# Attention scores computed one tile ahead, in 64x64 quadrants, beside a squared-ReLU layer

**Profile.** One profiled execution on the slowest core, in us unless ns is written; L12 is line 12 of the kernel. 1 busy time (PEld: TensorE's weight loads), 2 busy tenths in 40 slices (PEclk: granted clock), 3 DMA queues, 4 the chain that ended last, 5 costly groups with the idle time before them and its releaser, 6 DMA issues.

```text
span 726.4 us, 12213 instructions
## 1 busy us (share of the span) xinstructions
PE 717.2 (99%) x4480; PEld 601.6 (83%) x4480; DVE 397.3 (55%) x666; ACT 277.2 (38%) x442; POOL 213.3 (29%) x194
## 2 busy tenths in 40 slices
PE   8999999999999999999999999999999999999997
PEld 6887788778888788877877888888899999999997
DVE  6575564444444345434534344366766666666663
ACT  2553344222322224222422234353544444444443
POOL 7644442544045514444155201000111111111110
PEclk9999999999999999999999999999999999999999
DMA  8625551232203420222223120030000000000000
GB/s 227 194 71 146 157 146 51 66 88 77 77 0 100 116 76 11 76 76 79 73 62 81 31 79 0 1 97 20 12 23 23 22 22 22 22 22 22 22 22 33
DMA packets 30634, 46.18 MB, mean 64 GB/s; under 512 B 3216, under 2 KB 22288, under 8 KB 30608
## 3 DMA queue, kind: packets, MB, share of 16 engines
q1 hardware_dynamic: 28736, 40.91, 19.5%
q10 hardware_dynamic: 1872, 4.92, 2.4%
HBM read 37.16 MB, written 8.65 MB: 63 GB/s over the span
## 4 chain that ended last, share of the span: by engine, by line
PE 95%; DVE 1%; ACT 1%; issue 0%; POOL 0%; POOLq 0%
PE ps L820 17%; PE ps L822 16%; PE ps L821 16%; PE ps L941 13%; PE ps L980 9%; PE ps L984 5%; PE ps L839 3%; PE ps L967 3%; PE ps L878 2%; PE ps L883 2%; PE ps L815 2%; PE ps L812 2%; PE ps L811 2%; PE ps L850 2%; PE ps L827 1%; PE ps L860 0%
## 5 line engine op out<-in xcount | busy, mean ns | idle before, releaser
L520 ACT ACTIVATE relu<-ps 128x512 f32<-128x512 f32 x96 | 57.3, 596 | 181.8 <-PE ps L822 175.3
L695 DVE SCALAR_TENSOR_TENSOR ps<-ps,relu 128x512 f32<-128x512 f32 x96 | 67.2, 700 | 97.6 <-ACT relu L520 97.6
L386 POOL TENSOR_TENSOR attn<-ident,ruk 128x512 f32<-128x512 f32 x42 | 43.0, 1046 | 224.3 <-DVE ruk L659 221.4
L820 PE MATMUL ps<-xT_hi,win_hi 128*128 128x512 f32 x270 | 105.0, 389 | 0.0
L821 PE MATMUL ps<-xT_lo,win_hi 128*128 128x512 f32 x270 | 105.0, 389 | 0.0
L822 PE MATMUL ps<-xT_hi,win_lo 128*128 128x512 f32 x270 | 105.0, 389 | 0.0
L820 PE MATMUL ps<-g_hi,wout_hi 128*128 128x512 f32 x252 | 102.4, 406 | 0.0
L822 PE MATMUL ps<-g_hi,wout_lo 128*128 128x512 f32 x252 | 98.5, 391 | 0.0
L821 PE MATMUL ps<-g_lo,wout_hi 128*128 128x512 f32 x252 | 98.4, 391 | 0.0
L436 POOL TENSOR_TENSOR rstd<-var,minus_half 128x1 f32<-128x1 f32 x24 | 13.2, 551 | 238.2 <-DVE var L751 238.2
L941 PE MATMUL ps<-win_hi,xs 128*128 128x512 f32 x288 | 83.0, 396 | 0.0
(11 more groups left out here) (147 smaller groups left out, 1192.6 us busy)
## 6 DMA issues: line engine op xcount, KB each, us to landing
rkv<-tok SPq DMA_DIRECT2D x20, 576.0 KB, 5.2
rkT<-rk SPq DMA_DIRECT2D x44, 192.0 KB, 3.4
out<-rkv SPq DMA_DIRECT2D x24, 192.0 KB, 1.9
x_heads<-y_heads SPq DMA_DIRECT2D x40, 96.0 KB, 4.3
xT<-x_heads SPq DMA_DIRECT2D x20, 192.0 KB, 2.5
x2T<-w_in ACTq DMA_DIRECT2D x6, 384.0 KB, 3.6
x2T<-w_out ACTq DMA_DIRECT2D x6, 384.0 KB, 3.3
rkT<-w_in SPq DMA_DIRECT2D x3, 512.0 KB, 3.8
```

Source lines behind the costliest of these rows:

```text
L386: nc.gpsimd.tensor_tensor(attn_of(i, j)[half], ident[:].unsqueeze(1).to_broadcast([P, PAIRS, C]), sums[:, half].unsqueeze(2).to_broadcast( ...
L520: nc.scalar.activation(relu[:], ps[:, HB0 + f % 2], ACT.Relu).then_inc(relu_done, 1)
L695: nc.vector.scalar_tensor_tensor(out=square, in0=square, scalar=0.0, in1=relu[:], op0=ALU.max, op1=ALU.mult).then_inc(square_done, 1)
L820: nc.tensor.matmul(out_ap, w_hi, x_hi, start=first, stop=False)
```

**Starting point.**

| | before |
|---|---|
| median of 3 runs | 728.18 us (727.24 to 728.2) |
| profiled execution, its own time | 728.16 us |
| its span in the profile | 726.4 us |
| granted TensorE clock over the span | 1.00 |
| steady spacing of the wide 128x512 fp32r matmuls | 0.227 us from start to start |
| mask of one half (DVE, line 650, 44 of them) | 745 ns |
| diagonal of one half (POOL, line 386, 42) | 1046 ns |
| r/k scaling of a tile (POOL, line 404, 20) | 2390 ns |
| busy TensorE, 0 to 40 us | 35.88 us |
| busy TensorE, 40 to 420 us, in five stretches | all of it |

**Task.**

```python
for t in range(S):                       # attention, per batch and head
    cur = outer(u * k[t], v[t])
    y[t] = r[t] @ (state + cur)
    state = w[:, None] * state + outer(k[t], v[t])
x  = y as (3072, 384)                    # tokens x heads*dims
h  = maximum(x @ w_in, 0)                # 384 -> 2048
x2 = (h * h) @ w_out                     # 2048 -> 384
h2 = x2 @ w_in2                          # 384 -> 1024
s  = h2 * softmax(h2)
out = layernorm(s) * g_ln @ w_out2       # 1024 -> 384
```

**Patch.** Scores are no longer at slots of their own. Those of tile i+1 are issued right behind the outputs of tile i, at slots 3, 6, 9 and 12; those of the first tile in the loop are issued at slot 0 of the first block. Each score matrix is made of matmuls with 64 key columns: one of 64x128 and one of 64x64, the block under the diagonal being left out (in the early tiles both are 64x128). Heads 4 to 7 have the two halves of their keys swapped on the partitions, so four neighbouring matmuls lie in the four quadrants of the array; the rows of k and v and the tables for mask and diagonal are swapped in the same way, and rows are loaded with three transfers instead of one. One half of the scores goes to bank 7, the other to one of the two hidden banks. The state's addition goes to bank 5. VectorE now writes the diagonal, after the mask, in place of GpSimd. The last tiles' state updates are left out, and the last attention block is peeled from the loop.

```diff
+def banks_of(i, j):   # after the early tiles
+    ... else (7, HB0 + j % 2)
+def added_of(i, j):
+    return ps[:, 7, 0:PAIRS * D] if early(i) else ps[:, 5, 2 * C:2 * C + PAIRS * D]

 # SyncE
+def load_rows(i, j, a0, a1, loaded):
+    mine = rkv_of(i, j)
+    rows = tok[bass.ds(i, 1)].rearrange("a p (w n) -> (a p) w n", n=DM)[:, a0:a1]
+    sp.dma_start(mine[:, a0:a1, 0:DM // 2], rows[:, :, 0:DM // 2]).then_inc(loaded, 16)
+    for half in range(2):
+        sp.dma_start(mine[half * HALF:(half + 1) * HALF, a0:a1, DM // 2:],
+                     rows[(1 - half) * HALF:(2 - half) * HALF, :, DM // 2:]).then_inc(loaded, 16)

 # GpSimd: prepare() no longer calls diagonal(); POOL_SETUP 7 -> 12

 # VectorE
+def mask_ahead(i, j):
+    dve.wait_ge(scores_done, i + 1)
+    dve.sem_inc(mask_begun, 1)
+    for half in (1, 0):
+        last = nc.vector.copy_predicated(pairs(attn_of(i, j)[half]), by_pair(causal[:].bitcast(I32)), ...)
+        if half:
+            last.then_inc(borrowed_free, 1)
+def diagonal(i, j):
+    dve.wait_ge(ruk_summed, i + 1)
...
+        nc.vector.copy_predicated(pairs(attn_of(i, j)[half]), by_pair(places[:].bitcast(I32)), ...).then_inc(masked, 1)
 def block_of(g, attention, weights=False, last=False):
...
+        if attention and weights and f == 1:
+            attend(J, 0)
+        if attention and f - 1 in SLOTS:            # SLOTS = (3, 6, 9, 12)
+            if not (last and j == J - 1):
+                mask_ahead(i + 1, (j + 1) % J)
+            if not last:
+                update_state(i, j)
+            if not (last and j == J - 1):
+                sum_ruk(i + 1, (j + 1) % J)
+                diagonal(i + 1, (j + 1) % J)

 # TensorE
+def score_blocks(mine, banks, whole):
+    for low in range(PAIRS // 2):
+        for block in range(2):
+            for q in (low, low + PAIRS // 2):
+                c = block if q < PAIRS // 2 else 1 - block
+                for half in range(2):
+                    rows, at = slice(half * HB, half * HB + D), q * C + block * HALF
+                    first = q * C if whole else at
+                    last = nc.tensor.matmul(ps[c * HB:(c + 1) * HB, banks[half], first:(q + 1) * C],
+                                            mine[rows, 1, at:at + HALF], mine[rows, 0, first:(q + 1) * C],
+                                            start=True, stop=True, skip_group_check=True)
+    return last
 def outputs(i, j, g, f, last):
     pe.wait_ge(state_ready, ...)
     pe.wait_ge(masked, 2 * i + 2)
+    pe.wait_ge(y_copied, i)                      # not for the first
+    if not last:
+        update(i, j)
+    if not final:
+        pe.wait_ge(rkT_scaled, i + 2)
+        pe.wait_ge(g_lo_done, g * FT1 + f + 2)
...
     done.then_inc(att_done, 1)
+    if not final:
+        scores_ahead(i + 1, (j + 1) % J)
 def block_of(g, attention, weights=False, last=False):
...
+        if attention and weights and f == 1:
+            pe.wait_ge(borrowed_free, 1)
+        if attention and f - 1 in SLOTS and not (last and f - 1 == SLOTS[-1]):
+            pe.wait_ge(borrowed_free, g * J + SLOTS.index(f - 1) + 2)
         if f + 1 < FT1:
             hidden(g, f + 1, weights)
-        if attention and 0 <= j < J and p == 0:
-            scores((g + 1) * J + j, j)
+        if attention and weights and f == 0:
+            ...
+            scores_ahead(J, 0)
+        if attention and f in SLOTS:
+            outputs((g + 1) * J + j, j, g, f, last)
         project(g, f, weights)
```

More of the change, by code:

```diff
@@ L43 @@
 SUBS = 4
-TILE_SLOTS = 3
+SLOTS = (3, 6, 9, 12)
 W1C = 2 * DM
@@ L52 @@
 WARM, WARM_WAIT, WARM_LAST = 18, 4, 6
-POOL_SETUP = 7
+POOL_SETUP = 12
 POWERS_DONE, SETUP = 11, 13
@@ L104, in build @@
         u_all = sb("u_all", [P, DM])
-        causal = sb("causal", [P, C])
+        causal = sb("causal", [P, 2, C])
         ident = sb("ident", [P, P])
+        places = sb("places", [P, 2, C])
         state = sb("state", [P, J, PAIRS * D])
@@ L147, in loaded @@
         def loaded(engine, what, i, j):
-            sems, each = ((ld_rk, 32), (ld_rkv, 16))[what]
+            sems, each = ((ld_rk, 32), (ld_rkv, 48))[what]
             if early(i):
@@ L181, in banks_of, with by_pair, pairs @@
         def banks_of(i, j):
-            return ((5, 6), (0, 1), (2, 3), (5, 6))[j] if early(i) else (5, 6)
-        ADDED = ps[:, 7, 0:PAIRS * D]
+            return ((5, 6), (0, 1), (2, 3), (5, 6))[j] if early(i) else (7, HB0 + j % 2)
+        def added_of(i, j):
+            return ps[:, 7, 0:PAIRS * D] if early(i) else ps[:, 5, 2 * C:2 * C + PAIRS * D]
         def y_of():
             return ps[0:KR, 5:7, 0:2 * C].rearrange("p a (b n) -> p b a n", b=2)
+        def by_pair(table):
+            return table.unsqueeze(2).to_broadcast([P, 2, PAIRS // 2, C])
+        def pairs(x):
+            return x.rearrange("p (a b) n -> p a b n", a=2)
         def chunk_weights(j):
@@ L218, in build @@
         mask_begun, masked = sem("mask_begun"), sem("masked")
+        borrowed_free, diag_begun = sem("borrowed_free"), sem("diag_begun")
         att_done = sem("att_done")
@@ L275, in load_tile @@
                                  rk[bass.ds(i, 1), half].rearrange("a d n -> (a d) n")).then_inc(ld_rk[buffer], 16)
[L276 to L279, removed]
+                load_rows(i, j, 0, 2 if early(i) else 3, ld_rkv[buffer])
             def load_v(j):
-                rows = tok[bass.ds(j, 1)].rearrange("a p n -> (a p) n")
-                sp.dma_start(rkv_of(j, j)[:, 2], rows[:, 2 * DM:]).then_inc(ld_v[j], 16)
+                load_rows(j, j, 2, 3, ld_v[j])
             sp.wait_ge(init_dve, 1)
@@ L364, in _ @@
             pool.wait_ge(pool_ready, 4)
-            nc.gpsimd.affine_select(out=causal[:], in_=causal[:], compare_op=ALU.is_gt, fill=0.0, base=0,
+            nc.gpsimd.affine_select(out=causal[:, 0], in_=causal[:, 0], compare_op=ALU.is_gt, fill=0.0, base=0,
                                     pattern=[[1, C]], channel_multiplier=-1).then_inc(pool_ready, 1)
+            for half in range(2):
+                pool.wait_ge(pool_ready, 5 + half)
+                here = causal[half * HALF:(half + 1) * HALF, 1]
+                nc.gpsimd.affine_select(out=here, in_=here, compare_op=ALU.is_gt, fill=0.0,
+                                        base=-(1 - half) * HALF, pattern=[[1, C]],
+                                        channel_multiplier=-1).then_inc(pool_ready, 1)
+            pool.wait_ge(pool_ready, 7)
             nc.gpsimd.affine_select(out=ident[:], in_=ident[:], compare_op=ALU.not_equal, fill=1.0, base=0,
@@ L369, in _ @@
             nc.gpsimd.memset(minus_half[:], -0.5).then_inc(pool_ready, 1)
+            pool.wait_ge(pool_ready, POOL_SETUP - 3)
+            nc.gpsimd.tensor_copy(places[:, 0], ident[:]).then_inc(pool_ready, 1)
+            for half in range(2):
+                nc.gpsimd.tensor_copy(places[:, 1, half * HALF:(half + 1) * HALF],
+                                      ident[:, (1 - half) * HALF:(2 - half) * HALF]).then_inc(pool_ready, 1)
             def products(i, j):
@@ L378, in products, with diagonal @@
                 nc.gpsimd.tensor_tensor(mine[:, 0], mine[:, 0], mine[:, 1], ALU.mult).then_inc(ruk_done, 1)
[L380 to L383, removed]
+            def diagonal(j):
+                pool.wait_ge(ruk_summed, j + 1)
                 sums = ruk[:, j].rearrange("p (q a) -> p a q", a=2)
                 for half in range(2):
-                    nc.gpsimd.tensor_tensor(attn_of(i, j)[half], ident[:].unsqueeze(1).to_broadcast([P, PAIRS, C]),
-                                            sums[:, half].unsqueeze(2).to_broadcast([P, PAIRS, C]), ALU.mult).then_inc(
-                                                diag_ready, 1)
+                    for b in range(2):
+                        two = slice(b * PAIRS // 2, (b + 1) * PAIRS // 2)
+                        last = nc.gpsimd.tensor_tensor(
+                            attn_of(j, j)[half][:, two], places[:, b].unsqueeze(1).to_broadcast([P, PAIRS // 2, C]),
+                            sums[:, half, two].unsqueeze(2).to_broadcast([P, PAIRS // 2, C]), ALU.mult)
+                    last.then_inc(diag_ready, 1)
             def decayed(i, j):
@@ L399, in decayed, with prepare @@
                                         k_decay[:, :, 0:D], ALU.mult).then_inc(k_dec_ready, 1)
-            def prepare(i, j):
+            def prepare(i, j, last=False):
                 loaded(pool, 0, i, j)
@@ L406, in prepare @@
                 products(i, j)
-                diagonal(i, j)
-                decayed(i, j)
+                if not last:
+                    decayed(i, j)
             products(0, 0)
@@ L417, in _ @@
             pool.wait_ge(early_y_done, 1)
-            diagonal(3, 3)
+            diagonal(3)
             decayed(2, 2)
@@ L422, in _ @@
                 prepare(J + j, j)
-            with pool.Fori(2, NB) as a:
+            with pool.Fori(2, NB - 1) as a:
                 for j in range(J):
```

(125 more changed lines are left out.)

**Estimate beforehand.** The prediction took TensorE to bound the kernel and summed -7 (scores), -1.6 (updates), +2.5 (first-block wait) and +1 (opening) to -5 us, so 723 us, with 718.5 to 728.5 us in 8 of 10 cases.

**Effect.** Change in run time: -1.6%.

| | before | changed |
|---|---|---|
| median | 728.19 us (4 runs) | 716.40 us (4 runs, 716.15 to 716.63) |
| span of the profiled execution | 726.4 us | 714.4 us |
| first hidden matmul of block 0 starts at | 38.85 us | 38.58 us |
| first matmul of the second layer (`hidden2`) starts at | 492.37 us | 480.32 us |

The ratio is 0.9841, with a 95% interval of 0.9824 to 0.9858: the change is 11.8 us faster. The forecast was 723 us, with a range down to 718.5.

A forecast was written before the change was run, and what follows sets the result against it.

The forecast's parts named there:

- TensorE bounds the kernel: Whole kernel, also where the change acts: TensorE is busy 717.2 of 726.4 us, so its time in the loop counts.
- 32 score records take 0.96 us, at 36 and 24 ns each, so 0.14 us are saved: Each tile's scores: 16 records at 36 ns and 16 at 24 ns, against 1.10 us before, save 0.14 us.
- Placed behind the outputs, the scores save another interruption, 0.2 us: Each tile's scores, right behind the outputs, no longer interrupt the wide matmuls a second time: about 0.2 us saved.
- The four last updates fall away, 0.39 us each, 1.6 us: Last tiles: four state updates are dropped at 0.39 us each, saving 1.6 us.
- A wait of 2 to 3 us in the first block for the borrowed bank: First block: VectorE also splits weights and masks late, so TensorE waits 2 to 3 us; no wait in the steady loop.
- The opening gets 1 us longer by the split loads: At the start: row loads in three issues, with packets of 768 bytes, may push the opening chain by 1 us.
- The way to a slower kernel, records of 60 ns and more: Scores: 32 records at 60 ns or more, plus bank waits in several slots, give about 735 us; slower had chance 0.13.
- VectorE had room: Engine loads after the change: GpSimd's load falls and VectorE has room; no size was given.

**Why the forecast had the side right and the size wrong.**

The kernel became 11.8 us faster (728.19 to 716.40 us), where 5 us were forecast and the range ended 2.1 us above what was measured. The main cause is TensorE time: what a tile's attention adds between the wide matmuls of the first large layer, their restart included (its insertion), fell from 3.48 to 2.85 us, by 0.63 us where 0.34 us had been forecast. Those 0.29 us in 19 tiles are 5.5 us of the 6.6 us by which the forecast was off; the opening is another 1.3 us. With the quadrants alone the kernel became 5.1 us faster; with the new place, the dropped updates and 128-column scores it became 3.9 us faster, once GpSimd was kept out of VectorE's way; the other 2.8 us come only when both are there.

- **TensorE bounds the kernel**: right. It is busy 717.2 us of 726.4 before and 704.1 of 714.4 after, and the account of its small groups gives the whole difference of 12.0 us.
- **32 score records take 0.96 us, at 36 and 24 ns each, so 0.14 us are saved**: this term was mis-sized, and it is the step that failed. The 36 ns for the 128-column records came from the 0.58 us between the first state record and the next wide matmul, the end of the group included, and were about right: in the new scores that part takes 0.60 us (0.83 less 0.22 for the 64-column records). The 24 ns for the 64-column records were too much. They came from the update records, which go two at a time, one in each column half, a pair every 45 ns. In quadrants four 64-column records go at a time, every 56 ns, which is 14 ns each; 16 x 10 ns are 0.16 us. From the first score record to the next wide matmul it was 1.10 us before, and with quadrants alone, at the old slots, 0.83 us, not 0.96: 0.26 us of insertion saved. The kernel with quadrants alone took 722.89 us, 5.1 us less than before.
- **Placed behind the outputs, the scores save another interruption, 0.2 us**: the second term that was mis-sized. It is right for the placement by itself and too small beside the quadrants, where it is 0.37 us (0.63 less 0.26). With 128-column scores behind the outputs a tile took 3.29 us, 0.19 us less than before. In quadrants the scores gain another 0.18 us from that place: 0.12 us between the state matmuls, which are in quadrants too, and the scores (0.47 us from start to start, in place of 0.59 us), and 0.05 us in the scores themselves, which take 0.85 us behind the state and 0.90 us behind a wide matmul.
- **The four last updates fall away, 0.39 us each, 1.6 us**: right; the insertions shrank by 0.36 us each, 1.4 us.
- **A wait of 2 to 3 us in the first block for the borrowed bank**: the mechanism was right and the size too large: TensorE waits 0.98 us until VectorE has masked the first half. The forecast did not have the 0.84 us ahead of these scores, in which VectorE still reads the bank that they borrow; together it is 1.8 us. The first tile's scores also stand apart and pay for their own interruption, so that this tile gives back 3.1 us. No other slot waits for the bank, as forecast.
- **The opening gets 1 us longer by the split loads**: it did not; block 0 began 0.27 us sooner. No run isolates why.
- **The way to a slower kernel, records of 60 ns and more**: did not come. With the block under the diagonal computed too, the 32 records took 1.05 us in place of 0.85, so a record costs by its columns. This case was priced at about 735 us; its own terms (728 + 16, less 4 for the second interruption and 1.6 for the updates) give 738 us.

That the swap matters was not in the forecast at all. Undoing it cost 5.5 us (721.93 us): with it each column half of the array gets as many wide as narrow blocks, and without it one half gets all the wide ones and a tile's insertion is 3.04 us, as if no block were left out. About 3.7 us of the 5.5 are that (0.19 us in 19 tiles); 1.4 us are two slots in which VectorE and GpSimd collided, and 0.5 us a later start of the loop.

The forecast also said that VectorE had room. It has, but not at any time: placement alone made the kernel slower than before (729.99 us), because VectorE's diagonal ran into GpSimd's scaling of the next tile; with GpSimd held back until the diagonal was written, the same kernel took 724.25 us. The change avoids most of that by being quicker: in the steady loop its diagonal starts 5.83 us behind the last wide matmul ahead of the attention, where it is 6.22 us with 128-column scores. So it starts at least 0.64 us before GpSimd's scaling in all but 2 of 20 tiles; in those two the lead is 0.48 and 0.60 us, and the diagonal takes 3.6 us. The margin is hundredths of a microsecond in several tiles, and nothing in the kernel's waits enforces it.

One rule bears on the 0.12 us: the Trainium skill, "TensorEngine Tiling (Array Packing)", Tiling Modes, Key Properties, says that changing the tiling mode drains TensorE while changing the tile alone does not. The traces agree: 0.47 us from state to scores where both are in quadrants, 0.59 us where the scores take the full column width. That the mode is the cause is not shown: the wider scores also have a longer weight load (183 ns; 133 ns in quadrants), and the runs do not separate the two.

**What to carry to other kernels.**

Take the price of a small matmul from records that run as many at a time as the new ones will: two at a time in column halves were 24 ns each, four at a time in quadrants 14 ns, with columns alike (48 and 64). Cost a packed group of small matmuls by (duration less one record) / (records - 1), and count the restart of the wide matmuls once per group; an interval up to the next wide matmul mixes the two. When work is left out of one kind of block, see to it that each quadrant's share shrinks: here the column half with all the wide blocks set the time. After moving work on VectorE or GpSimd, look at the lengths of their instructions and not only at their order: in the kernel with 128-column scores an added wait on GpSimd gave back 5.7 us.

**What the runs showed of the hardware.**

- Matmul records in 64x64 quadrants, four neighbours in four quadrants: 32 of 128 columns span 1.05 us, 32 of which half have 64 columns 0.85 us. When the 64-column ones all lie in one column half, it is 1.05 us again. In one quadrant 128-column records start 0.11 us apart, 64-column ones 0.06 us.
- From the first state record to the first score record it was 0.47 us with both in quadrants and 0.59 us with scores of 128 columns behind the same state matmuls.
- VectorE's diagonal, two copies that have both inputs in SBUF (table and sums), lasted 3.6 us when its second copy came behind one GpSimd tensor operation and 4.6 us when it came behind two, in place of 1.4 us. The second copy ended about 0.6 us behind the GpSimd operation. Whichever of second copy and scaling had started 0.04 us or more before the other went first. What decides whether GpSimd's second operation also goes ahead of the copy is open: in cases of either kind it had started when the first ended. TensorE waited behind every diagonal of 4.6 us (10 with 128-column scores, 5 with the block under the diagonal computed, 2 with the swap undone), and behind none of 3.6 us. Copies with the data in PSUM (the masks) were not lengthened: in the kernel before, 38 of the 40 in the loop ran beside GpSimd's operations, and all took 731 to 765 ns. The Trainium skill, "GPSIMD Engine Reference", Specifications, names contention with VectorE instructions that have two SBUF inputs; the traces agree, with 2.2 or 3.2 us for one encounter.
